# Half-row transposes, gate parts and logits on VectorE, later preferences, slot inputs from two sums, interleaved output tiles

## What was changed

- `turn` makes sixteen transposes of 64 rows, one half of the rows into each of two banks, where it made eight of 128 rows.
- For most tiles VectorE, not ScalarE, copies the gate parts (`keep_parts`, in the middle of the masks) and takes the logits (`take_logits`, behind the normalization). ScalarE keeps both for the last tiles.
- The preferences of the first 20 tiles and their first comparison (`prefer`, `first_hits`) stand behind the normalizations of tiles 21 and 22; they stood ahead of those of tiles 22 and 23.
- The slot inputs are the sum of two products (`acc` with `twice`, the last block's sum with `faded`); before, VectorE first added the last block's sum to `acc`.
- Near the end, the first halves of output tiles come in three places between pieces of the second layer.

```diff
             def turn(n):
                 for i in range(H):
-                    t = nc.tensor.transpose(ps[0:KC, 4 + i // 4, (i % 4) * P:(i % 4) * P + P], sc[n % 3][:, i, :],
-                                            ident[:, :])
+                    for wh in range(2):
+                        q = slice(64 * wh, 64 * wh + 64)
+                        t = nc.tensor.transpose(ps[0:KC, 4 + wh, i * 64:(i + 1) * 64], sc[n % 3][q, i, :], ident[q, q])
...
-            pe.wait_ge(s["soft_added"], E)
+            pe.wait_ge(s["sum_kept"], 1)
+            pe.wait_ge(s["s_step"], 8)
             for c in range(DC):
-                t = mm(ps[:, 5, ...], lhsT=acc[R, c * P:(c + 1) * P], rhs=faded[R, :], start=True, stop=True)
+                mm(ps[:, 5, ...], lhsT=acc[R, c * P:(c + 1) * P], rhs=twice[R, :], start=True, stop=False)
+                t = mm(ps[:, 5, ...], lhsT=hs[R, 1, c * P:(c + 1) * P], rhs=faded[R, :], start=False, stop=True)
...
             first_halves(0, 6)
-            layer2(1, 3, E)
+            layer2(1, 3, 5)
             first_halves(6, 9)
+            layer2(1, 5, E)
+            first_halves(9, 10)
             spread_slots(1)
-            first_halves(9, HALVED // 2)
+            first_halves(10, HALVED // 2)
...
 # ScalarE, attention
-                if n > 1:
+                if n > NN - 3:
                     take_logits(n - 2)
...
-                if n > 0:
+                if n > NN - 4:
                     keep_parts(n - 1)
...
+            take_logits(NN - 2)
             store_x(NN - 1)
-            take_logits(NN - 2)
...
 # ScalarE, slots
+            act.wait_ge(s["soft_summed"], E)
+            a.copy(hs[R, 1, :], ps[R, 4, :]).then_inc(s["sum_kept"], 1)
...
 # VectorE, masks(n, den_of)
                 for i in range(H):
+                    if i == HP and den_of is not None and den_of > 0:
+                        keep_parts(den_of - 1)
...
 # VectorE, attention
-                if n == NN - 2:
-                    dve.wait_ge(s["g_out"], EARLY)
-                    prefer(0, EARLY, early_go)
-                if n == NN - 1:
-                    early_go(first_hits(0, EARLY))
                 if n + 3 < NN:
                     masks(n + 3, n)
                 norms(n)
+                if 0 < n < NN - 3:
+                    take_logits(n - 1)
+                if n == NN - 3:
+                    dve.wait_ge(s["g_out"], EARLY)
+                    prefer(0, EARLY, early_go)
+                if n == NN - 2:
+                    early_go(first_hits(0, EARLY))
...
 # VectorE, slots
-            soft_add(E - 1)
...
+            go(w.tensor_scalar(twice[R, :], faded[R, :], fade[R, 0:1], None, ALU.mult))
```

More of the change, by code:

```diff
@@ L131, in program @@
         eps = sb(att, "eps", [P, H])
-        pT = [sb(att, f"pT{i}", [P, H, P]) for i in range(2)]
+        pT = [sb(att, f"pT{i}", [P, 2 * H, 64]) for i in range(2)]
         xo = [sb(att, f"xo{i}", [P, DM]) for i in range(XB)]
@@ L199, in program @@
         fin = sb(end, "fin", [P, 3])
+        twice = sb(end, "twice", [P, SLOTS])
         dens = sb(end, "dens", [P, SLOTS])
@@ L204, in program @@
         sinT = sb(end, "sinT", [P, DC, SLOTS])
-        _gap = sb(end, "gap", [P, ROUTED // 4 - (4 * DC * F - 4 * TB * DM) // 4 - 464])
+        _gap = sb(end, "gap", [P, ROUTED // 4 - (4 * DC * F - 4 * TB * DM) // 4 - 496])
         w2a = sb(end, "w2a", [P, DC * F])
@@ L235, in program @@
           rows_in0 rows_in1 rows_in2 w1_in w2_in filled drained soft_step tops_step tops_ready soft_exped soft_summed soft_added
-          y_turned y_kept y_scored l_kept l_turned l_out e_turned e_kept
+          y_turned y_kept y_scored l_kept l_turned l_out e_turned e_kept sum_kept
           units_in last1_in lg_out lg_in comb_step comb_shifted s_step s_act s_pe pair_used
@@ L612, in weigh @@
                         j = mm(ps[64 * wh:64 * wh + 64, 6, h * D:(h + 1) * D],
-                               lhsT=pT[n % 2][0:KC, i, 64 * wh:64 * wh + 64],
+                               lhsT=pT[n % 2][0:KC, wh * H + i, :],
                                rhs=vwin[b % 2][0:KC, 2 * t2 + wh, h * D:(h + 1) * D], start=True, stop=True)
@@ L922, in _ @@
             busy(3)
-            pe.wait_ge(s["soft_added"], E)
+            pe.wait_ge(s["sum_kept"], 1)
+            pe.wait_ge(s["s_step"], 8)
             for c in range(DC):
-                t = mm(ps[:, 5, c * SLOTS:(c + 1) * SLOTS], lhsT=acc[R, c * P:(c + 1) * P], rhs=faded[R, :],
-                       start=True, stop=True)
+                mm(ps[:, 5, c * SLOTS:(c + 1) * SLOTS], lhsT=acc[R, c * P:(c + 1) * P], rhs=twice[R, :],
+                   start=True, stop=False)
+                t = mm(ps[:, 5, c * SLOTS:(c + 1) * SLOTS], lhsT=hs[R, 1, c * P:(c + 1) * P], rhs=faded[R, :],
+                       start=False, stop=True)
             t.then_inc(sem_pe, 1)
@@ L929, in _ @@
             pe.wait_ge(s["units_in"], 16 * UNITS)
-            pe.wait_ge(s["s_step"], 10)
+            pe.wait_ge(s["s_step"], 11)
             def hidden(pair):
@@ L1039, in keep @@
                     act.wait_ge(s["pv_done"], n - 1)
-                a.copy(pT[n % 2][0:KC, :, :], ps[0:KC, 4:6, :].rearrange("p a (b c) -> p (a b) c", c=P)
+                a.copy(pT[n % 2][0:KC, :, :], ps[0:KC, 4:6, :].rearrange("p a (b c) -> p (a b) c", c=64)
                        ).then_inc(s["pT_ready"], 1)
@@ L1197, in _ @@
             keep_slots(0)
-            halves(0, 0, 6)
+            halves(0, 0, 10)
             keep_slots(1)
-            halves(0, 6)
+            halves(0, 10)
             halves(1)
@@ L1225, in dens_of, with keep_parts, take_logits @@
                 w.reciprocal(rden[:, :], spare).then_inc(s["den_step"], 1)
+            def keep_parts(n):
+                dve.wait_ge(s["part_done"], n + 1)
+                if n > 1:
+                    dve.wait_ge(s["gated"], n - 1)
+                w.tensor_copy(lgp[n % 2][:, :], ps[:, 7, 0:P]).then_inc(s["part_kept"], 1)
+            def take_logits(n):
+                dve.wait_ge(s["gated"], n + 1)
+                w.tensor_copy(logit[:, n, :], ps[:, 7, P:P + E]).then_inc(s["g_out"], 1)
             def masks(n, den_of=None):
@@ L1538, in _ @@
             go(w.tensor_scalar(massed[R, :], faded[R, :], mass[R, 0:1], None, ALU.mult))
+            dve.wait_ge(s["soft_exped"], 2 * E)
+            go(w.tensor_scalar(twice[R, :], faded[R, :], fade[R, 0:1], None, ALU.mult))
             dve.wait_ge(s["s_pe"], 2)
@@ L1583, in _ @@
             take_spread(0)
-            halves(0, 1, 9)
+            halves(0, 1, 11)
             take_spread(1)
-            halves(0, 9)
+            halves(0, 11)
             halves(1)
```

## The computation

```python
# attention: q, k, v are (4, 8, 768, 64); window 16, block 32
k_sum, v_sum = max of k, mean of v over each block of 32
scores = concat(scale * q @ k.T inside the window, scale * q @ k_sum.T + log(32))
a = exp(scores - max); a = a / (sum(a) + 1e-9)
x = (a @ concat(v, v_sum)) as (3072, 512)
# routing: 8 experts of capacity 384
logits = x @ w_gate
for (token, expert) in order of falling logit: assign, unless the token has one or the expert is full
x[mask_e] = relu(x[mask_e] @ w1[e]) @ w2[e]
# slots: 32 slots, 4 for each of 8 experts
l = x @ phi
d = exp(l - max over tokens); d = d / (sum over tokens + 1e-9)
slot_input = d.T @ x
slot_out[e] = relu(slot_input[e] @ w1[e]) @ w2[e]
c = softmax of l over the slots
out = c @ slot_out
```

## Baseline

| what | before |
|---|---|
| median of three executions | 657.5 us |
| the profiled execution, its own time | 659.25 us |
| its span in the profile | 657.5 us |
| granted TensorE clock, mean | 0.956 |
| TensorE busy | 590.0 us, 90% of the span |
| VectorE busy | 295.8 us, 45% |
| ScalarE busy | 203.1 us, 31% |
| 64.05 to 94.05 us (six tiles of attention): TensorE, ScalarE, VectorE busy | 28.67, 26.10, 23.45 us of 30.00 |
| 608 to 641 us (slot layers): TensorE busy, DMA share | 31.87 us of 33.00, 0.95 |
| 641 to 657.5 us (end): TensorE busy, DMA share | 6.23 us of 16.50, 0.86 |

### Its profile

How to read it: one execution, slowest core, us unless ns; L and a number is a source line. 1 busy time by engine, 2 the same in 40 slices (tenths; PEclk the granted TensorE clock), 3 DMA queues, 4 the chain that set the end, 5 groups by cost and what they waited for, 6 DMA issues and landing times.

```text
span 657.5 us, 12861 instructions
## 1 busy us (share of the span) xinstructions
PE 590.0 (90%) x4750; PEld 337.0 (51%) x4750; DVE 295.8 (45%) x1125; ACT 203.1 (31%) x683; POOL 116.6 (18%) x157
## 2 busy tenths in 40 slices
PE   3899999842399999999999999999999999998993
PEld 2667777631255464455455445546446546544453
DVE  4868687656735524534733633552440220002323
ACT  4978888810111031032022113113103104111113
POOL 5717433010200202202102022020210110102000
PEclk9999999975589999999999999999999999998997
DMA  8976761148522260550343322223043236306998
GB/s 355 413 295 242 253 251 51 66 172 376 191 110 93 84 256 4 177 233 25 144 160 130 128 72 106 108 69 129 18 162 128 67 113 256 121 11 259 384 374 290
DMA packets 22302, 112.97 MB, mean 172 GB/s; under 512 B 2608, under 2 KB 9392, under 8 KB 15600
## 3 DMA queue, kind: packets, MB, share of 16 engines
q1 hardware_dynamic: 16032, 98.97, 38.6%
q0 software_dynamic: 2768, 7.08, 3.8%
q10 hardware_dynamic: 3456, 6.29, 2.5%
HBM read 99.35 MB, written 12.98 MB: 171 GB/s over the span
## 4 chain that ended last, share of the span: by engine, by line
PE 78%; DVE 10%; ACT 4%; issue 3%; DMA 2%; POOL 1%; DVEq 0%; ACTq 0%; SPq 0%; POOLq 0%
PE ps L815 28%; PE ps L847 24%; ACT sc L1031 3%; PE ps L938 2%; DVE hit L1403 2%; PE ps L964 2%; PE ps L612 2%; PE ps L583 2%; PE ps L593 2%; PE ps L705 2%; PE ps L749 1%; PE ps L756 1%; PE ps L622 1%; PE ps L977 1%; PE ps L632 1%
## 5 line engine op out<-in xcount | busy, mean ns | idle before, releaser
L815 PE MATMUL ps<-xT,w1s 128*128 128x384 f32 x512 | 192.1, 509 | 0.0
L847 PE MATMUL ps<-w2s,hT 128*128 128x512 f32 x384 | 174.7, 600 | 0.0
L815 PEld LDWEIGHTS ps<-xT,w1s 128*128 128x128 f32 x512 | 90.7, 192 | 47.3 <-issue 5.4
L847 PEld LDWEIGHTS ps<-w2s,hT 128*128 128x128 f32 x384 | 69.8, 190 | 71.5 <-issue 69.2
L1089 ACT ACTIVATE hT<-ps 128x384 f32<-128x384 f32 x92 | 43.6, 489 | 158.9 <-PE ps L815 146.6
L1031 ACT ACTIVATE sc<-sc,nmax 128x120 f32<-128x120 f32 x192 | 73.6, 390 | 3.2 <-DVE nmax L1236 3.2
L520 POOL DMA_INDIRECT xg<-x_rows,idx x24 | 29.1, 1211 | 199.5 <-DVE idx L1371 166.2
L1089 ACT ACTIVATE yb<-ps 128x512 f32<-128x512 f32 x24 | 14.3, 597 | 123.0 <-PE ps L847 123.0
L1236 DVE CUSTOM_DVE_ANT_0 sc<-ps,mask 128x120 f32<-128x120 f32 x192 | 41.3, 273 | 8.7 <-PE ps L583 5.8
L1403 DVE TENSOR_TENSOR hit<-rm,piv 128x768 bf16<-128x768 f32 (+1 forms) x35 | 39.1, 1119 | 1.2
L1089 ACT ACTIVATE xT<-ps 128x384 f32<-128x384 f32 (+2 forms) x32 | 14.1, 490 | 78.4 <-PE ps L749 41.2
(11 more groups left out here) (247 smaller groups left out, 676.5 us busy)
## 6 DMA issues: line engine op xcount, KB each, us to landing
w1s<-w SPq DMA_DIRECT2D x8, 2048.0 KB, 7.5
w2s<-w SPq DMA_DIRECT2D x8, 2048.0 KB, 7.5
units<-v SPq DMA_DIRECT2D x7, 2048.0 KB, 11.8
units<-v SPq DMA_DIRECT2D x10, 1024.0 KB, 10.5
vwin<-vw SPq DMA_DIRECT2D x8, 1024.0 KB, 12.8
x_rows<-xo ACTq DMA_DIRECT2D x24, 256.0 KB, 4.0
vwin<-vw SPq DMA_DIRECT2D x2, 2048.0 KB, 12.3
out<-units SPq DMA_DIRECT2D x16, 256.0 KB, 3.3
```

The lines of the kernel that those rows point to most:

```text
L815: i = mm(ps[:, 2 + fc % 2, 0:CAP], lhsT=w1s[:, c, fc * P:(fc + 1) * P], rhs=xT[:, c, :], start=c == 0, stop=c == DC - 1)
L847: i = mm(ps[:, 4 + j, :], lhsT=hT[:, fc, j * P:(j + 1) * P], rhs=w2s[:, fc, :], start=fc == 0, stop=fc == FC - 1)
```

## Forecast, written ahead of the run

Attention was taken as bound by no single engine but by a loop alternating between TensorE and VectorE. A 2.5 us loss less gains of 0.5, 1.2, 1.2, 0.1 and ScalarE's half microsecond gave 656.5 us, between 651.5 and 661.0.

## Timing with the edit

The edit hardly moved the run time (+0.28%).

The changed kernel takes 660.39 us (median of 20, 658.44 to 662.76) where the kernel before takes 658.1 us (median of 20, 656.25 to 660.28). The ratio is 1.0028, with a 95% interval of 1.0016 to 1.0041: 0.28% slower, which is 1.8 us of 658.1. The traced execution took 662.76 us with a span of 660.9 us, 3.4 us more than the traced one before; it is the slowest of the 20, so its pieces are read for where they lie and not added up to the median.

A forecast was written before the change was run, and what follows sets the result against it.

The forecast's parts named there:

- the ring's term in the sum: Attention's ordinary tiles: two VectorE copies cost 0.4 us a tile against about 0.2 us of room; 2.5 us of loss.
- ScalarE's relief: Attention: ScalarE, freer without the copies, pays for part of the loss and no more; half a microsecond.
- Half-row transposes: Attention: shorter transposes help TensorE only where it is the limit, with twice the weight loads; 0.5 us of gain.
- Later preferences: Last attention tiles: the 1.48 us comparison, moved behind the last normalization, no longer delays the last flip; 1.2 us of gain.
- Interleaved output tiles: Kernel's end: tiles between second-layer pieces fill most of a 1.4 us store gap, unless DMA is full; 1.2 us of gain.
- Slot inputs from two sums: Slot inputs: a VectorE add is saved but the products double; 0.1 us of gain.
- a way to the other side: Attention: the full 0.4 us on some eighteen tiles, 7 us, less 3 us of gains: 661.5 us; slower had chance 0.37.

## Afterwards

### Why the prediction was wrong

The forecast was 656.5 us, a small gain as the sum of a loss in attention and gains elsewhere. The kernel took 660.39 us where the kernel before took 658.1, 0.28% slower.

- **Main cause: the copies that moved to VectorE.** With the gate parts and the logits copied by ScalarE again and everything else of the change kept, the kernel took 656.83 us, 0.27% faster than before; with them on VectorE it is 0.28% slower. They turn the change from a gain into a loss and are worth 0.55%, 3.6 us (some 2 to 5 us by the intervals). Alone on the kernel before they cost 0.24% (0.01 to 0.48%). The mechanism is the one the forecast named: scores, masks, normalization and flip form a ring between TensorE and VectorE, and both copies lie in it. Nearly all ordinary tiles (those in which TensorE neither sums windows of values nor joins the sums) take 4.32 to 4.60 us from flip to flip in the kernel before and 4.68 or 4.71 after. In 100 us of attention the flips wait 7.9 us with the copies on VectorE, and 5.2 us with only the copies put back.
- **The step that failed is the ring's term in the sum, 2.5 us of loss.** The forecast took 0.4 us a tile for both copies, less about 0.2 us of room in the old ring, and took the tiles with windows, in which TensorE also sums the values of the next batch, as held by TensorE. The 0.4 was near: the trace with only the logits put back gives 0.22 us for the gate parts and 0.13 for the logits. The room was not there: with only the copies put back an ordinary flip already waits 0.35 us for the normalization. And the ring is closed in the tiles behind those with windows too, where TensorE also waits 1.2 us for block maxima that VectorE now reduces later. With the copies on VectorE the twelve ordinary tiles lose 3.3 us and these two 1.9 us, 5.2 us in all against the trace with only the copies put back, and 4.1 us against the kernel before.
- **ScalarE's relief: 0.5 us forecast.** It shows in the tiles with windows and nowhere else that was found: these three gain 1.8 us against the trace with only the copies put back. In the second and third, 0.8 us of it, the flips no longer wait for logits that ScalarE takes behind the sums of the windows; where the rest comes from was not followed up. In the ordinary tiles ScalarE only waits longer for the transposes, 15.6 us instead of 7.1 in 100 us.
- **Half-row transposes: 0.5 us of gain forecast, none measured.** Sixteen transposes take 0.68 us from first start to last end where eight took 1.07. But with these transposes alone the kernel took 658.83 us against 658.86, and the second and third tile with windows took 6.78 and 6.80 us where they took 6.76 and 6.87; the 1.14 us that the three such tiles gained in the changed kernel needed the copies off ScalarE as well.
- **A term that the sum did not have: a stop of TensorE without any wait.** It stands in a tile that had none before and that takes 7.98 us instead of 5.19 in the trace of the changed kernel, a loss nearly as large as that of the copies. It is no rival to them, because it is in the trace with only the copies put back too (8.27 us), and that kernel is faster than before. A second stop, of 1.02 us, is in the trace of the changed kernel and not in that one; how often it comes in the timed executions is not known, so about 1 us of the 3.6 may be its. When 128 semaphore increments that nobody waits for were put at the head of TensorE's program, the stop left its tile (5.01 us) and another came some 15 us after the same scores. So it is not tied to the work of that tile; its cause stays open. That it is the fetch of the next piece of TensorE's program behind the loads of keys and queries is argued only, from one 16 KB packet of the instruction queue about 1 us ahead of it; such a packet passed at 71.6 us in the kernel before, among the same loads, without a stop. The Trainium skill, Runtime: NRT & Kernel Launch, section Instruction fetch mechanics, says that instructions are refilled in blocks of 16 KiB, 256 instructions, and that crossing a block is mostly hidden. The packets of that queue have this size in the trace (33 of them, 0.54 MB); that the stop of 1.27 us is such a crossing no run here shows.
- **Later preferences: 1.2 us forecast, 1.64 us in the trace.** The tiles from flip 20 to flip 23 took 11.66 us instead of 13.30, and the last flip waited 0.35 us instead of 1.39. No run took this part out alone.
- **Interleaved output tiles: 1.2 us forecast, a loss of 0.24 us in the trace.** The first eight stores were issued in 5.32 us instead of 7.38, as forecast. But the second layer's last piece ends later by the products put ahead of it, the products of the second halves start 9.98 us after the first output product instead of 8.81, and the next four stores took 5.78 us instead of 2.96. The gap was moved, not filled.
- **Slot inputs from two sums: 0.1 us forecast, 0.04 us in the trace**, from the last expert product to the slot layer.

The forecast named a way to the other side: 7 us for the full cost of the ring, less 3 us of gains, which ends at 661.5 us, just outside the stated range. Its direction is what happened, at half the size: the copies cost 3.6 us, and the rest of the change gains 1.8. That 661.5 lies near the measured 660.39 is luck in part.

### What to carry to other kernels

Before work is moved from a busy engine to one with idle time, follow the ring that the target engine closes with the bottleneck: a copy of 0.15 us lands on every turn of it, even on an engine that is busy 45% of the span. A faster piece on one side of such a ring only lengthens the wait on its other side; here 0.39 us less of transposes became 0.31 us more of idle TensorE. And where the stores at the end of a kernel follow the products, products moved ahead fill one gap and open another if the last piece of work is ready later than before.

### What the runs showed of the hardware

- TensorE stopped within a row of 32 products that wait for nothing, for 1.27 to 1.66 us, after the same product in four kernels with the same program up to there, and elsewhere when 128 instructions were put ahead. In the changed kernel the granted clock was 0.50 for the 3.4 us from 73.8 us, behind that stop; with the half-row transposes alone it stayed at 1.00 behind a stop of 1.59 us.
- Transposes of 64 rows and 120 columns start about every 27 ns: 16 weight loads span 0.54 us, where each takes 135 ns by itself. The Trainium skill, TensorEngine Tiling (Array Packing), section Key Properties, says that different tiles load weights and multiply in parallel. The trace agrees: 16 loads of 135 ns would be 2.2 us one after the other. The eight loads of 128 rows in the kernel before, of 145 ns each, span 0.85 us, one about every 100 ns.
- A semaphore increment at the head of TensorE's program took between 0.09 and 0.16 us: 128 of them ended at 20.65 us at the latest and moved the first scores there from 9.72.
